# One down product of the second MLP moved between two runs of score matmuls

**Trace summary.** How to read it: one execution, slowest core, us unless ns; L and a number is a source line. 1 busy time by engine, 2 the same in 40 slices (tenths; PEclk the granted TensorE clock), 3 DMA queues, 4 the chain that set the end, 5 groups by cost and what they waited for, 6 DMA issues and landing times.

```text
span 786.9 us, 25069 instructions
## 1 busy us (share of the span) xinstructions
PE 741.9 (94%) x10264; PEld 617.6 (78%) x10264; DVE 504.0 (64%) x1075; ACT 444.3 (56%) x952; POOL 164.4 (21%) x242
## 2 busy tenths in 40 slices
PE   2659989899999999999999999999999999999997
PEld 2548789678988888888888888878888888887886
DVE  6795886868748767546868546868635864623333
ACT  5786785776835757625756724766633673422322
POOL 5342140341303313111313111322101300000000
PEclk9988999999999999999999999999999999999999
DMA  6605718757443744343545342444532433424652
GB/s 177 220 23 189 267 71 291 249 180 252 173 164 108 238 154 150 120 159 109 202 140 183 136 160 102 146 174 151 169 143 87 158 126 128 159 81 152 205 194 90
DMA packets 34017, 125.49 MB, mean 159 GB/s; under 512 B 5104, under 2 KB 10608, under 8 KB 33904
## 3 DMA queue, kind: packets, MB, share of 16 engines
q1 hardware_dynamic: 33264, 123.13, 45.6%
q10 hardware_dynamic: 640, 0.75, 0.3%
HBM read 105.39 MB, written 17.30 MB: 156 GB/s over the span
## 4 chain that ended last, share of the span: by engine, by line
PE 86%; ACT 4%; issue 3%; DVE 3%; DMA 2%; SPq 1%; POOL 0%; DVEq 0%; ACTq 0%; POOLq 0%
PE hid L674 25%; PE acc L691 25%; PE flex L624 12%; PE flex L655 12%; PE flex L552 4%; PE flex L638 3%; PE flex L592 2%; PE flex L579 2%; ACT att L1064 1%; ACT r_right L1064 1%; PE flex L567 1%; PE flex L603 1%; PE flex L527 1%; PE flex L556 1%; DMA r_right<-in_rO 1%
## 5 line engine op out<-in xcount | busy, mean ns | idle before, releaser
L674 PE MATMUL hid<-y_hi,w 128*128 128x512 f32 (+1 forms) x624 | 202.2, 382 | 0.8 <-ACT y_hi L1064 0.5
L691 PE MATMUL acc<-g_hi,w 128*128 128x512 f32 (+1 forms) x624 | 197.4, 377 | 1.6 <-DVE g_lo L936 1.0
L1300 POOL TENSOR_TENSOR k_t<-k_t,w_up 128x256 f32<-128x256 f32 x120 | 91.3, 778 | 224.0 <-PE flex L552 176.6
L674 PEld LDWEIGHTS hid<-y_hi,w 128*128 128x128 f32 x624 | 115.6, 189 | 23.3 <-issue 1.6
L691 PEld LDWEIGHTS acc<-g_hi,w 128*128 128x128 f32 x624 | 114.9, 188 | 23.5 <-issue 1.6
L932 DVE TENSOR_TENSOR act<-act 128x512 f32<-128x512 f32 (+1 forms) x104 | 75.0, 721 | 83.2 <-ACT g_hi L1064 83.0
L1064 ACT ACTIVATE act<-hid 128x512 f32<-128x512 f32 (+1 forms) x104 | 59.0, 567 | 122.1 <-PE hid L674 115.1
L1064 ACT ACTIVATE r_right<-r_t 64x256 f32<-64x256 f32 x240 | 100.6, 419 | 44.9 <-DVE r_t L846 41.7
L674 PE MATMUL hid<-y_lo,w 128*128 128x512 f32 (+1 forms) x312 | 116.7, 374 | 0.0
L691 PE MATMUL acc<-g_lo,w 128*128 128x512 f32 (+1 forms) x312 | 116.5, 373 | 0.0
L936 DVE TENSOR_TENSOR g_lo<-act,g_hi 128x512 fp32r<-128x512 f32 (+1 forms) x104 | 75.4, 725 | 3.6
(11 more groups left out here) (114 smaller groups left out, 1083.6 us busy)
## 6 DMA issues: line engine op xcount, KB each, us to landing
w<-split_w SPq DMA_DIRECT2D x88, 768.0 KB, 4.5
split_w<-w SPq DMA_DIRECT2D x16, 768.0 KB, 5.6
r_t<-in_rT SPq DMA_DIRECT2D x11, 512.0 KB, 5.1
w_t<-in_wT SPq DMA_DIRECT2D x11, 512.0 KB, 6.1
k_t<-in_kT SPq DMA_DIRECT2D x11, 512.0 KB, 5.4
v_n<-in_vN SPq DMA_DIRECT2D x12, 384.0 KB, 4.1
out<-o_stage SPq DMA_DIRECT2D x5, 768.0 KB, 7.6
o_stage<-in_w2in SPq DMA_DIRECT2D x16, 192.0 KB, 3.8
```

Source lines behind the costliest of these rows:

```text
L674: last = mm(hid[:, cols], w2[:, step % RING, w, k * P:(k + 1) * P], y[:, k, cols], start=n == 0, stop=n == len(terms) - 1)
L691: last = mm(acc[:, d, cols], w2[:, step % RING, w, rows], gx[:, step % 2, cols], start=j == 0 and n == 0, stop=j == final and n == 2, skip ...
L1300: e.tensor_tensor(halves(k_t[K_BUF[l + 1]][:, half(h)], l)[:, :, 0, :], left, right_w, ALU.mult).then_inc(k_ready[h], 1)
```

**Timings so far.**

- time, median of 3 (lowest to highest): 788.85 us (785.47 to 791.26)
- the profiled execution: its time, its span: 788.64 us, 786.9 us
- TensorE matmul busy: 741.9 us (94%)
- VectorE, ScalarE, GpSimd busy: 504.0 us (64%), 444.3 us (56%), 164.4 us (21%)
- chain that ended last: TensorE, ScalarE, issue, VectorE, DMA: 86%, 4%, 3%, 3%, 2%
- granted TensorE clock, mean: 0.991

**Task.**

```python
for t in range(S):                                   # attention, per batch and head
    y[t] = r[t] @ (state + (u * k[t])[:, None] * v[t])
    state = w[t][:, None] * state + k[t][:, None] * v[t]
h = x @ w_in                                         # MLP1: 384 -> 1024
solu = h * softmax(h)
x = layer_norm(solu) * g_ln @ w_out                  # 1024 -> 384
h = x @ w2_in                                        # MLP2: 384 -> 2048
out = maximum(h, 0) ** 2 @ w2_out                    # 2048 -> 384
```

**Change tried.** In entry 3 of TensorE's table, the two halves of score level 3 go from slots 15 and 14 to 16 and 15, and the down product of slot 16 goes to slot 14. The order from slot 12 on was level 2 (both halves), level 3 (both halves), down of piece 8, hidden1 of MLP1; it becomes level 2, down of piece 8, level 3, hidden1. No other engine's table is changed.

```diff
 PE_AT = [
...
-    {"level": ((4, 3), (10, 9), (13, 12), (15, 14), (21, 23), (24, 25)), "bonus": (7, 8), "k_natural": 31, "output": 34, "state": 38,
-     "read_state": 33, "hidden1": ((1, 5), (17, 20)), "ln": (35, 39), "narrow": (26, 22, 36), "up": (2, 6, 11, 18, 27, 30, 37, 40), "down": (0, 16,
+    {"level": ((4, 3), (10, 9), (13, 12), (16, 15), (21, 23), (24, 25)), "bonus": (7, 8), "k_natural": 31, "output": 34, "state": 38,
+     "read_state": 33, "hidden1": ((1, 5), (17, 20)), "ln": (35, 39), "narrow": (26, 22, 36), "up": (2, 6, 11, 18, 27, 30, 37, 40), "down": (0, 14,
      19, 28, 29, 32, 41, 42)},
```

**Effect.** The edit cost 0.6% of the run time.

The changed kernel took 793.16 us, the median of 6 executions (790.73 to 795.31), beside 788.12 us for the kernel before (6 executions, 785.47 to 791.26): a ratio of 1.006, with a 95% interval of 1.0038 to 1.0082. A second comparison on one chip, of 12 executions with 29 of the kernel before, gave 791.96 beside 789.06 us: 1.0021, with an interval of 1.0003 to 1.004. The change makes the kernel slower, by some 2 to 5 us.

What follows compares the result with a forecast made beforehand. TensorE, 94% busy, was taken to bound the kernel. A 2.21 us delay less 0.44 us of slack loses 1.77 us, most of it reaching the end: 788.85 + 1.7 = 790.5 us, range 786.8 to 793.5.

Steps and rivals of the forecast that it cites:

- the idle 2.40 us could not be filled: TensorE, two matmuls before level 2's end: the gap, read as instructions coming late, should stay despite the move.
- the product pushes level 3 back by 2.21 us: TensorE: the moved down product (step 8) runs behind the gap and delays level 3 by its own 2.21 us.
- the delay goes through GpSimd and ScalarE to the ReLU: Level 3 feeds GpSimd's carry of k, which releases ScalarE; its later ReLU then ends near 152.6 instead of 150.39 us.
- the 0.44 us of slack: Between the ReLU's end at 150.39 us and the next up product's start at 150.83: delay expected to come free.
- 2.21 - 0.44 = 1.77: TensorE's predicted wait ahead of the next up product: level 3's delay less the slack, 1.77 us lost.
- the sum: Forecast built from what holds TensorE up in this turn, its stream being only reordered: 788.85 + 1.7 = 790.5 us.
- most of the loss reaches the end: Behind the up product TensorE is nearly full, so most of the 1.77 us should reach the kernel's end.

Runs made afterwards that it cites:

- the six traces: One traced execution each: kernel before, changed, changed again, hidden1 as filler, changed with ReLU first, eight matmuls more; spans 785.3 to 792.1 us.

**Why the prediction was right.**

The main cause: the moved product delays level 3 by 2.3 us, level 3 delays GpSimd's carry and with it ScalarE, where the ReLU of hidden piece 10 stands behind the copies that wait for the carry, and TensorE then stands idle 1.48 us ahead of the up product of piece 11, a wait that the kernel before doesn't have. From the start of unit 3's score level 1 to the end the changed kernel takes 2.5 us longer in the traces.

- *That the idle 2.40 us could not be filled* held. The prediction took it for late instructions because it fell 62 matmuls into level 2's 64, not between the levels. After the change the stop stands after the same 62 matmuls, and with eight matmuls added ahead of it in the kernel before, it stood after 54. What is put behind it can't fill it.

- *That the product pushes level 3 back by 2.21 us* held: measured from the end of the stop, the product's first matmul comes at once (0.18 us) and level 3 after 147.42 - 144.96 = 2.46 us; before, level 3 came some 0.1 us after the stop's end. That is about 2.3 us. Another product of nine matmuls (of the first MLP) in the same place, with the down product left behind level 3, brought the same wait (1.59 us) and cost no less (792.77 us beside 791.96 for the change), so the delay matters, and not which product makes it.

- *That the delay goes through GpSimd and ScalarE to the ReLU* held; the 0.44 us of slack on that way were 0.30. From the end of the stop to the start of the up product it was 150.83 - 145.77 = 5.06 us before and 151.93 - 144.96 = 6.97 us after: 1.91 us more, where the prediction had 2.21 - 0.44 = 1.77. The difference is in the slack: in the changed kernel the up product starts 0.14 us after the ReLU's end (151.21 + 0.58 = 151.79), so 0.14 of the 0.44 us is the way from ScalarE to TensorE and was never free. The ReLU's end itself came 2.21 us later, counted from the stop's end, and 2.21 - 0.30 = 1.91. Taking the ReLU, with the squaring that follows it, ahead of the two copies that wait for GpSimd, and nothing else, removed the wait; the same stretch was then 150.02 - 144.69 = 5.33 us, and the median 789.30 instead of 791.96 us. By the times alone that gain is not clear of noise (ratios to the kernel before of 0.9985 to 1.0035 and 1.0003 to 1.004); what shows the cause is that the wait is gone from the trace.

- *What the sum left out* is small. The 5.33 - 5.06 = 0.27 us that stay in that stretch with the ReLU first are mostly the cost of breaking the small matmuls into two runs: behind a run of 128x32 matmuls the first 128x512 matmul takes 0.33 us to the next instead of the usual 0.23 (145.14 to 145.47 in the changed kernel), and the last one ahead of the next small run takes 0.33 too (147.09 to 147.42).

- *That most of the loss reaches the end* held, and TensorE's fullness is why: behind that up product it stands idle for only 5.1 us of the some 635 that follow (4.3 us in the kernel before), so hardly anything takes the time back. The 2.5 us at the end are 2.9 with the stops set aside (0.17 + 2.40 us before, 0.57 + 1.62 after), and of these 1.9 stand at that up product. The rest comes in small pieces much later (0.32 us of idle time at 200.8 us and 0.29 at 422.4, neither of them in the trace of the kernel before, and 0.85 instead of 0.48 at 611.0), and isn't assigned. Such small stops differ among the six traces.

- *The time*: 790.5 us was forecast, 1.7 above the kernel before. That the path was right is shown by the waits; that the time of the first comparison, 793.16 us, still fell within the range (up to 793.5) owes something to luck, since its rise is about three times the forecast one. The first comparison gave 5.0 us (1.0038 to 1.0082), the second 2.9 by medians and 1.7 by the ratio (1.0003 to 1.004). The traces bear out about 2.4 us. What the first comparison has above that is not explained by any wait that the trace shows in or behind the changed turn, and the trace is that of its fastest execution. Executions of one kernel spread over 7 to 9 us (786.89 to 793.86 for the changed one, 784.75 to 793.42 for the one before), and the traces differ by 4.5 us before the turn begins, where the kernels are the same; that the rest is this spread is likely, but was not shown.

**What to carry to other kernels.**

Before an idle place is filled, look at what stands on either side of it: here a gap that cut through a run of like instructions, with "issue" as its releaser, was no wait of the work behind it, and what was put there only came later. Then follow the work that is pushed back through the engines that it feeds, in their own order, to the next thing that the full engine needs: the slack there, less the time that the handing over takes (0.14 us here), is all the delay that comes free, and an engine with time to spare on the way (ScalarE stood idle 3.91 us) may take the needed operation first.

**What the runs showed of the hardware.**

TensorE's instructions come in transfers of 16,384 bytes on queue q8: all of its 82 transfers in the kernel before have that size. In all six traces the two stops of this turn lie one such piece apart: between them stand 55 + 9 + 62 matmuls (63 + 9 + 54 in the kernel with eight matmuls added), each with a weight load, which is 252 instructions; waits on semaphores, which the timeline doesn't count, come on top. The Trainium skill, "Runtime: NRT & Kernel Launch", section "Instruction fetch mechanics", says that instructions are fetched in 16 KiB blocks of 256; the trace agrees. It also calls the cost of crossing a block "mostly hidden"; over the whole kernel before the trace agrees (beside the 82 transfers, 7 waits of TensorE end with "issue", 7.1 us in all), but at this place it was not hidden: the second stop took 1.31 to 2.40 us.

The length of the stop goes with the moment at which that transfer starts. In the kernel before it started at 143.43 us, took 0.98 us, and TensorE went on 1.36 us after it. TensorE had taken up the piece ahead at 139.71, so the start came 3.7 us later; in the other five traces 2.5 to 3.2 us, with the shorter stops. From the taking up to the start the DMA engines were full, with a share of 0.93 to 1.02 in the six traces. The next transfer, on quiet queues (a share of 0.00 to 0.06), started 1.05 to 1.36 us after the piece ahead had been taken up. How full the queues were doesn't set the length among the six (the longest delay, that of the kernel before, goes with the lowest share, 0.93); in each of them the share fell within the 0.6 us behind the start, in the kernel before from 0.75 to 0.18. The views by stretch of the kernel before show the queues ahead of the stop and during it (each engine's busy time and count, then the clock, the DMA share and GB/s):

```profile
139.00:143.40 4.40, 4.20 (x183) 3.25 (x172) 3.65 (x10) 3.69 (x9) 3.04 (x4) 1.00 0.93 325
143.40:145.80 2.40, 0.03 (x1) 0.03 (x2) 2.37 (x7) 1.57 (x3) 0.16 (x1) 1.00 0.05 16
```

That the data transfers in flight hold the instruction transfer up until they thin out is what this suggests; no kernel here took them away to test it.
